# The ranking matmuls of the router take their 0/1 operands as float32r instead of float32

**Profile.** How to read it: one execution, slowest core, us unless ns; L and a number is a source line. 1 busy time by engine, 2 the same in 40 slices (tenths; PEclk the granted TensorE clock), 3 DMA queues, 4 the chain that set the end, 5 groups by cost and what they waited for, 6 DMA issues and landing times.

```text
span 636.8 us, 9809 instructions
## 1 busy us (share of the span) xinstructions
PE 624.7 (98%) x3488; PEld 556.4 (87%) x3489; DVE 292.2 (46%) x767; ACT 245.1 (38%) x518; POOL 75.1 (12%) x120
## 2 busy tenths in 40 slices
PE   8999999999999999999999999999999999999995
PEld 8888999898989898989898998989887788888884
DVE  5576556524512124512124424445467744771681
ACT  5775546422402012401013311312335754773671
POOL 6560000000000000000000001000011222221221
PEclk9999999999999999999999999999999999999998
DMA  8644134007999993300002321042356968593541
GB/s 271 206 123 141 46 104 145 23 1 226 237 262 223 273 246 140 101 31 0 0 0 75 111 96 60 14 122 92 115 154 214 374 201 265 186 367 82 162 158 22
DMA packets 51314, 90.27 MB, mean 142 GB/s; under 512 B 13128, under 2 KB 17736, under 8 KB 51280
## 3 DMA queue, kind: packets, MB, share of 16 engines
q1 hardware_dynamic: 47088, 82.15, 43.0%
q0 software_dynamic: 3520, 7.53, 4.7%
q10 hardware_dynamic: 672, 0.15, 0.1%
HBM read 64.15 MB, written 27.08 MB: 143 GB/s over the span
## 4 chain that ended last, share of the span: by engine, by line
PE 94%; DVE 2%; DMA 1%; issue 1%; ACT 1%; POOL 0%; ACTq 0%; POOLq 0%; DVEq 0%
PE ps_h L1101 31%; PE ps_y L1101 30%; PE ps_y L1187 10%; PE ps_h L1187 9%; PE ps_s L1013 3%; PE ps_o L1058 2%; PE ps_h L1001 2%; PE ps_s L1202 2%; PE ps_t L1028 1%; PE ps_s L1078 1%; PE ps_h L1125 1%; DMA raw<-u 1%; PE ps_t L1176 1%; PE ps_t L1068 1%; DVE w_lo_a L759 1%
## 5 line engine op out<-in xcount | busy, mean ns | idle before, releaser
L667 ACT ACTIVATE ht_hi<-ps_h 128x384 fp32r<-128x384 f32 (+1 forms) x104 | 48.5, 467 | 236.9 <-PE ps_h L1101 230.0
L1101 PE MATMUL ps_h<-xt_hi,w_hi_a 128*128 128x384 f32 (+1 forms) x400 | 131.0, 327 | 0.0
L1101 PE MATMUL ps_h<-xt_hi,w_lo_a 128*128 128x384 f32 (+1 forms) x400 | 129.4, 324 | 0.0
L1101 PE MATMUL ps_h<-xt_lo,w_hi_a 128*128 128x384 f32 (+1 forms) x400 | 129.4, 323 | 0.0
L1101 PE MATMUL ps_y<-w_hi_a,ht_hi 128*128 128x512 f32 x288 | 115.6, 401 | 0.0
L1101 PE MATMUL ps_y<-w_hi_a,ht_lo 128*128 128x512 f32 x288 | 112.7, 391 | 0.0
L1101 PE MATMUL ps_y<-w_lo_a,ht_hi 128*128 128x512 f32 x288 | 112.4, 390 | 0.0
L888 DVE SCALAR_TENSOR_TENSOR ht_lo<-ps_h,ht_hi 128x384 fp32r<-128x384 f32 (+1 forms) x104 | 54.7, 526 | 119.9 <-ACT ht_hi L667 119.6
L1101 PEld LDWEIGHTS ps_h<-xt_hi,w_hi_a 128*128 128x128 f32 x400 | 75.4, 188 | 0.5 <-DVE ht_lo L888 0.2
L1101 PEld LDWEIGHTS ps_h<-xt_lo,w_hi_a 128*128 128x128 f32 x400 | 75.4, 188 | 0.4
L1101 PEld LDWEIGHTS ps_h<-xt_hi,w_lo_a 128*128 128x128 f32 x400 | 75.3, 188 | 0.0
(11 more groups left out here) (162 smaller groups left out, 839.8 us busy)
## 6 DMA issues: line engine op xcount, KB each, us to landing
raw<-u SPq DMA_DIRECT2D x40, 512.0 KB, 4.7
x_sorted<-xg SPq DMA_DIRECT2D x4, 4112.0 KB, 43.7
raw<-w SPq DMA_DIRECT2D x32, 512.0 KB, 4.1
x<-u SPq DMA_DIRECT2D x24, 512.0 KB, 5.9
vt<-v SPq DMA_DIRECT2D x17, 256.0 KB, 2.9
xg<-x_sorted POOLq DMA_DIRECT2D x13, 257.0 KB, 5.2
kt<-k SPq DMA_DIRECT2D x8, 384.0 KB, 4.9
x_sorted<-xg SPq DMA_DIRECT2D x1, 2313.0 KB, 44.0
```

Source lines behind the costliest of these rows:

```text
L667: a.activation(ht_hi[:, pos, 0:P * tiles], ps_h[:, pos % 2, 0:P * tiles], ACT.Relu).then_inc(h_hi_done, 1)
L1101: ins = mm(dst, hi_lo[l], rhs_hi_lo[r], start=(first and n == 0), stop=(last and n == 2))
```

**Timings so far.**

| what | value |
|---|---|
| median of 3 runs | 637.68 us |
| the profiled execution's own time, its span | 638.43 us, 636.8 us |
| PE busy | 624.7 us (98%), 3488 instructions |
| PE weight loads busy | 556.4 us (87%), 3489 instructions |
| DVE busy | 292.2 us (46%) |
| ACT busy | 245.1 us (38%) |
| POOL busy | 75.1 us (12%) |
| chain that ended last | PE 94%, DVE 2%, DMA 1%, issue 1%, ACT 1% |

**Reference program.**

```python
def reference(q, k, v, probs1, w1, w2, w_skip, w_gate, u1, u2):
    # attention: batch 2, 8 heads, 576 positions, head 64, each position sees itself and the 63 before
    x = attention(q, k, v)                      # 1152 x 512
    # first layer: 4 experts, all of them for every row, 512 -> 1024 -> 512
    p = probs1 / (probs1.sum(-1, keepdims=True) + 1e-9)
    x = sum(p[:, e:e+1] * (relu(x @ w1[e]) @ w2[e]) for e in range(4))
    # second layer: 8 experts, at most one for a row
    active = x @ w_skip > 0
    logits = x @ w_gate
    e_idx, gate = argmax(logits), max(softmax(logits))
    out = x
    for e in range(8):
        rows = active & (e_idx == e)
        out[rows] += gate[rows] * (relu(x[rows] @ u1[e]) @ u2[e])
    return out
```

**Patch.** The four operands of the ranking matmuls become float32r tensors. Nothing but 0, 1 and small whole numbers is in them. GpSimd can no longer build two of them in place: it fills a scratch tile (`xr[:, 1, :]`, which holds turned rows much later) and copies it into `ones` and `earlier`; the zeros of `chosen_before` come from a subtraction. VectorE writes `chosen` and `chosen_before` as float32r and reads them as float32.

```diff
-    CONSTANTS = 15
+    CONSTANTS = 16
...
-        earlier = sb("earlier", [P, P])
-        ones = sb("ones", [P, P])
+        earlier = sb("earlier", [P, P], F32R)
+        ones = sb("ones", [P, P], F32R)
...
-        chosen = sb("chosen", [P, NT + 1, E2])
-        chosen_before = sb("chosen_before", [P, NT + 1, E2])
+        chosen = sb("chosen", [P, NT + 1, E2], F32R)
+        chosen_before = sb("chosen_before", [P, NT + 1, E2], F32R)
...
-            step(g.memset(earlier[:], 1.0))
-            step(g.affine_select(out=earlier[:], in_=earlier[:], pattern=[[1, P]], compare_op=ALU.is_ge,
+
+            step(g.memset(xr[:, 1, :], 1.0))
+            step(g.tensor_copy(ones[:], xr[:, 1, :]))
+            step(g.affine_select(out=xr[:, 1, :], in_=xr[:, 1, :], pattern=[[1, P]], compare_op=ALU.is_ge,
                                  fill=0.0, base=-1, channel_multiplier=-1))
-            step(g.memset(ones[:], 1.0))
+            step(g.tensor_copy(earlier[:], xr[:, 1, :]))
...
-            step(g.memset(chosen_before[:, 0, :], 0.0))
+            step(g.tensor_tensor(chosen_before[:, 0, :], expert_no[:], expert_no[:], ALU.subtract))
...
-                    d.tensor_tensor(chosen_before[:, t + 1, :], chosen_before[:, t, :], chosen[:, t, :],
+                    d.tensor_tensor(chosen_before[:, t + 1, :], chosen_before[:, t, :].bitcast(F32), chosen[:, t, :].bitcast(F32),
                                     ALU.add).then_inc(before_ready, 1)
```

More of the change, by code:

```diff
@@ L841, in route @@
                     count(d.tensor_scalar(away[:], active[:, t:t + 1], -float(NOBODY), float(NOBODY), ALU.mult, ALU.add))
-                    link(d.tensor_tensor_reduce(out=own_base[:], in0=list_base[:], in1=chosen[:, t, :], scale=1.0,
+                    link(d.tensor_tensor_reduce(out=own_base[:], in0=list_base[:], in1=chosen[:, t, :].bitcast(F32), scale=1.0,
                                                 scalar=0.0, op0=ALU.mult, op1=ALU.add, accum_out=row_base[:]))
                     link(d.tensor_tensor(row_base[:], row_base[:], away[:], ALU.add))
-                    d.tensor_tensor(chosen_before[:, t + 1, :], chosen_before[:, t, :], chosen[:, t, :],
+                    d.tensor_tensor(chosen_before[:, t + 1, :], chosen_before[:, t, :].bitcast(F32), chosen[:, t, :].bitcast(F32),
                                     ALU.add).then_inc(before_ready, 1)
@@ L854, in route @@
                     dve.wait_ge(rank_ready, t + 1)
-                    link(d.tensor_tensor_reduce(out=place_own[:], in0=ps_s[:, 1, 0:E2], in1=chosen[:, t, :], scale=1.0,
+                    link(d.tensor_tensor_reduce(out=place_own[:], in0=ps_s[:, 1, 0:E2], in1=chosen[:, t, :].bitcast(F32), scale=1.0,
                                                 scalar=0.0, op0=ALU.mult, op1=ALU.add, accum_out=place_row[:]))
@@ L977, in _ @@
             link(d.memset(slots_to[:, 0:1], 0.0))
-            link(d.tensor_tensor_scan(out=slots_to[:, 1:E2 + 1], data0=ones[0:1, 0:E2], data1=n_slots[:], initial=0.0,
+            link(d.tensor_tensor_scan(out=slots_to[:, 1:E2 + 1], data0=ones[0:1, 0:E2].bitcast(F32), data1=n_slots[:], initial=0.0,
                                       op0=ALU.mult, op1=ALU.add))
```

**Predicted.** The prediction took TensorE to bound the kernel where the change acts, with no idle time there. Eight shorter ranks were to take 1.6 us off 637.7 us, giving 636.1 us, between 635.3 and 637.3 us.

**Outcome.** The kernel needs nearly the same time, 0.28% less.

The changed kernel took 636.3 us (median of 12 runs, 635.61 to 637.16), the kernel before 637.84 us beside it (12 runs, 637.14 to 639.15). The ratio is 0.9972, with a 95% interval of 0.9965 to 0.9979. By it the change is worth 1.8 us, 1.3 to 2.2; by the medians it is 1.5 us. The time lies in the predicted range.

The account below looks back on a forecast made before the run.

Parts of the forecast that it names:

- Two records become one: On TensorE, each rank's matmuls in float32r show as two records in place of four, each with a weight load.
- What a record costs: In TensorE's stream a small record costs about 0.095 to 0.116 us, so each rank gives back 0.19 to 0.23 us.
- Eight ranks reach the end: Between the last dense expert's matmuls TensorE never idles, so eight shorter ranks bring the end forward 1.5 to 1.9 us.
- The ninth rank and the count give nothing: In the tail the chain runs through VectorE's small steps and TensorE is done before, so nothing is gained.
- GpSimd's copies are taken up by its wait: GpSimd's constants end about 0.7 us later, which its 2.81 us wait for ScalarE right after them takes up.

**Why the prediction was right in its time, and where its sum was not.**

The change took the 0/1 operands of the router's rank matmuls from float32 to float32r. The kernel went from 637.84 to 636.3 us, a ratio of 0.9972 (0.9965 to 0.9979), and the forecast was 636.1 us. The main cause is the one forecast: a float32 matmul runs as two records on TensorE, a float32r one as one. Each rank takes 0.23 us less of TensorE's stream, and where TensorE sets the pace, at five of the eight ranks between dense matmuls, all that follows comes earlier by it, 1.23 us in sum. With all of the change kept and only TensorE's reads put back to float32, the ratio was 0.9998 (0.9987 to 1.0008).

- **Two records become one: right.** The trace after has 19 matmuls fewer, two for each of nine ranks and one for the count. The Trainium skill, "FP8 and Floating Point Precision", section "TensorE Precision Notes", gives true FP32 four passes through the array. Here a float32 matmul shows two records and costs twice a float32r one (0.23 against 0.115 us); how many passes lie in a record no run shows.
- **What a record costs: right, at the upper end.** 0.19 to 0.23 us a rank were forecast, and a rank went from 0.38 to 0.15 us. Four float32r matmuls more made it 0.61 us and four float32 ones 1.06 us, so that a record of 8 columns costs 0.115 us whatever its type. That the columns are not what costs is borne out: in the kernel before, the eight logits records of 9 columns took 0.80 us of the stream (428.68 to 429.48) and the four records of a turn, 128 columns each, 0.41 us (426.79 to 427.20), 0.10 us each; only a dense record of 512 columns took more, 0.23 us. Whether it is the weight load or the issue no run parts. There was luck in the upper end: its 0.116 us came from the eight logits in the tail (0.93 us), where nothing overlaps the last record, while in the stream they cost 0.10. The Trainium skill, "TensorE: Matmul & The Clock Gate", section "LDWEIGHTS (loading the stationary operand)", has a weight load take its number of columns over 1.2, in ns, an estimate of 107 ns for the 128 columns of `ones`. The 0.115 us from record to record lie near it, while the weight load's own record lasts 0.19 us in these traces.
- **Eight ranks reach the end: wrong.** The prediction took it that TensorE had no idle time in the stretch, and that each microsecond taken from its stream brings all that follows forward. From the logits of the first tile to those of the last the stretch lost 1.33 us, not 8 x 0.23 = 1.84 us. Ranks 0, 1, 2, 4 and 5 gave 0.22 to 0.26 us each, rank 3 gave 0.02 us, rank 6 nothing and rank 7 0.09 us. Behind those three TensorE's next turn of a tile waits for VectorE, whose way from the logits there is hardly shorter: its small steps, with tiles 3 and 6 the low half of a weight piece (1.22 us) as well, and the addition of 0.75 us into the tile to be turned. That addition began 4.72 us after the logits of tile 3 in both kernels, 4.97 us after those of tile 6 in both, and 3.65 and then 3.58 us after those of tile 7. TensorE's weight loads waited 1.5 us for it after the change and 0.8 us before. The trace before already had the waits behind ranks 3 and 6 (0.28 and 0.55 us), which the prediction did not look for. With float32 put back in those three ranks alone the stretch kept 1.23 of the 1.33 us and the waits fell to 0.8 us again; with float32 put back in the other five, 0.05 us were left, and the time was that of the kernel before (0.9999, 0.9991 to 1.0008).
- **The ninth rank and the count give nothing: right.** From the start of the last logits to the start of VectorE's last small step in the tail (`slots_packed`), which ends the routing, it took 4.89 us before (473.56 to 478.45) and 4.89 us after (472.49 to 477.38), with both in float32r. After the change the count waits 0.4 us for VectorE's sum.
- **GpSimd's copies are taken up by its wait: right.** They took 0.29 us each, where at most 0.36 was expected, and the constants ended 0.57 us later (0.7 expected). GpSimd waited 2.45 us for ScalarE behind them, and 2.81 us before. The kernel with the copies and float32 reads was no slower than the one before (0.9998).

The corrected sum is 637.8 - 1.3 = 636.5 us, beside the 636.3 us measured. So the forecast time came nearer than its sum deserved, which is luck. What the change gave over the 1.3 us is in part settled by the span from the first to the last instruction, which is on record for every run. In a second timing of the changed kernel (ratio 0.9975) its mean span was 1.19 us (0.8 to 1.6) shorter than that of the kernel before, as the 1.28 us of its profile between the logits say, and another 0.27 us lay outside the span (1.84 us there in the one, 1.57 in the other); no run shows why. With float32 put back in ranks 3, 6 and 7 alone, the time lay 0.6 to 0.8 us above the changed kernel by the ratios, as if those ranks too had given their share, but the span was 0.97 us (0.7 to 1.3) shorter than before, and the intervals do not part it from the changed kernel.

The profiled spans, 636.8 and 634.8 us, differ by 2.0 us, more than the mean. Of that, 0.7 us lies in the first slot of the routed experts, where TensorE waits for VectorE and ScalarE, and these for a weight transfer. From the logits of the last tile to the first `y_gated` of ScalarE it took 19.64 us before and 18.89 and 19.05 us in two profiles of the changed kernel, but 18.70 us with float32 in ranks 0, 1, 2, 4 and 5, a kernel no faster than the one before. Over the eight profiles this part runs from 18.70 to 19.89 us. It goes with the landing of weight transfers: ScalarE waited 0.5 to 0.9 us for them in the three profiles with 18.70 to 19.05 us, and 2.1 to 3.3 us in the five with 19.30 to 19.89 (waits between 478 and 492 us). The waits of ScalarE for them there (engine, line, waited for: us in total, times, longest), before and then after:

```profile
ACT w_hi_b L579 <- DMA raw<-u: 1.6, 1, 1.6
ACT w_hi_a L579 <- DMA raw<-u: 1.4, 1, 1.4
```

```profile
ACT w_hi_b L581 <- DMA raw<-u: 0.9, 1, 0.9
```

It waited 3.0 us in the one profile and 0.9 us in the other. No run changed those transfers, so the cause of the shorter slot is not shown; the mean span, 1.19 us beside 1.28 between the logits, shows no such gain on the average.

**What to carry to other kernels.**

A small matmul between large ones cost by its records here, not by its columns, and operands of 0, 1 and small whole numbers (at most 9 in this kernel; no run tried larger) can go from float32 to float32r for half of them. A busy share of 98% does not say that each piece taken from TensorE reaches the end. Ask at each place what its next wait is for: the waits of the weight loads in the trace before named two of the three places that gave nothing. Put a mark that recurs (here the logits of each tile) against the other trace: the places with gain and without part at once, to some 0.04 us, where a dozen runs give the whole time to 0.4 us.

**What the runs showed of the hardware.**

- Between dense matmuls a float32 matmul of 128x128 by 128x8 cost 0.23 us of the stream and a float32r one 0.115 us, with no fee seen for the change of type: float32 copies placed before two float32r matmuls cost 0.114 us a record.
- The same stretch repeated to 0.04 us from run to run (14.31 and 14.34, 17.00 and 17.01, 7.41 and 7.40 us in two kernels with the same types; 14.07 and 14.11 us in two traces of the changed kernel), while its start moved between 381.56 and 382.85 us over the eight profiles.
- GpSimd's copies of 128x128 from float32 to float32r took 0.29 us, as long as its `affine_select` of that size before (0.29 us).
